# Storing the small inverses of a chunked recurrence matrix by matrix instead of element by element

## The chip, the cores and the metric

The kernel runs on one core of one Trainium2 chip. The metric is the device time of one execution in microseconds (us), taken as the median of several runs. All arithmetic is in float32, or in the rounded float32 form that TensorE also takes.

## The reference

Three stages follow one another. The first is a recurrence over 768 steps for each of 4 x 8 (batch, head) pairs, with a 40 x 40 state:

```python
for t in range(S):                                   # S = 768
    y[:, :, t] = np.einsum('bhd,bhde->bhe', rt, state)
    Sa = np.einsum('bhde,bhe->bhd', state, at)
    state_decay = state * wt[:, :, None, :] - np.einsum('bhd,bhe->bhde', Sa, bt)
    state = state_decay + np.einsum('bhd,bhe->bhde', vt, kt)
```

Then its output, seen as 3072 tokens of width 320, goes through two gated layers: `(sigmoid(x @ w_gate) * (x @ w_val)) @ w_out` with 1536 inner columns, and `h = x @ w_in; (h * sigmoid(1.702 h)) @ w_out` with 2048.

## The kernel before

The recurrence is done in 24 chunks of 32 steps. Within a chunk the dependence of every step on the steps before it is a lower triangular 32 x 32 matrix for each of the 32 (batch, head) pairs. Its inverse turns p (what the state before the chunk and the values contribute) into u for all 32 steps at once. The four batches lie in the four quarters of the 128 partitions; the matrices of two chunks (G = 2, 16 matrices in each quarter) are handled together, and stand in one 128 x 1024 tile.

These inverses are made in the following order. TensorE (PE) forms the products (line 635), VectorE (DVE) masks them into `lkt` (L1028), ScalarE (ACT) negates them into `lc` (L846), and DVE transposes `lc` in blocks of 32 x 32 into `ws` (L1062). GpSimd (POOL) solves in place on `ws` by substitution (L184 and L187). DVE then transposes `ws` into `xt` (L1067), eleven times in the kernel, once in every second chunk. The very first pair of chunks takes a shorter way: POOL solves two halves of 16 rows, `turn_halves` transposes the result twice into the two buffers of `xt` (L938, L939), PE makes the missing corner with `half1` and `half2` (L532, L544), and `join` adds it into `xt` (L955).

`xt` has the shape `[T, 2, C, C]` with T = 128 and C = 32: partition, buffer, and 32 x 32 numbers. In the kernel before, the last two axes are (row t, matrix q): the 32 numbers of one matrix on a partition are 32 words apart. PE reads it in the u block (L591), 32 small products for each chunk, of which each is recorded as two pairs of a weight load and a matmul, so 64 records of each kind:

```python
for h in range(H):
    for i in range(B):
        ins = mm(ps[b_rows(i), X0, ...], xt[b_rows(i), c // G % 2, :, c % G * H + h], head(p_nat[b_rows(i)], h), start=True, stop=True)
ins.then_inc(pe_u, 1)
```

The first operand after the output is the stationary one (loaded as weights, here 32 x 32), the second is streamed (32 x 40). In `half1` and `half2` it is the streamed operand that comes from `xt`.

The order of work on every engine is written out by hand in a loop over chunks (`for c in SLOTS`). On PE one chunk c holds, in this order: L565 (values through `lkt`), a gate product of the first gated layer (L457 to L461, eight products of 128 x 512), L574 (the state through `at`), L582, a contraction (L503 to L508), the u block L591, the transposes of `nat_a` (L446), a val product, more transposes, L623 (the new state, which waits for `wide_vu`, made from u by DVE in L1008), and so on to L684, L697 and L708. So the small products of the recurrence lie between large products of the first gated layer, which runs on earlier chunks' output from chunk 5 on. After chunk 24 PE runs the remainder of that layer and the second one.

On DVE, an odd chunk ends in this order: `svu` (L1055), the transposition L1062, the transposition L1067, `y_nat` (L1072, which waits for PE's L708), a copy (L1076), and `product` (L887), which waits for PE's third val product and releases the gate product of the next chunk on PE. `y_out` (after L1076) is waited for by PE ahead of L582 of the next chunk. L1067 waits for POOL (`solved`) and for the u block that last read the buffer, and releases the u block of the next chunk (`xt_out`).

Of the kernel before, what the change touches and what calls it, by code (L numbers as in the profile page):

```python
# [4 lines left out]
def whole(nc, ctx, ps, r, k, v, w, a, b, w_gate, w_val, w_out, w_in2, w_out2, out, gv_t, wo_t, x2_t, x2_out, stage, x2_stored, moe):  # L5
# [5 lines left out]
    B, H, S, D = r.shape  # L11
# [3 lines left out]
    G = 2  # L15
# [6 lines left out]
    HW = 64  # L22
    W2 = 64 + D
    FB = HD // C
    HALVES, HC = 1, C // 2
# [17 lines left out]
    def sb(name, shape):  # L43
        return buffers.enter_context(nc.sbuf_tensor(name, shape, F32))

    def sem(name):
        return ctx.enter_context(nc.semaphore(name))
# [23 lines left out]
    p_nat = sb("p_nat", [T, HD])  # L71
    y_nat = sb("y_nat", [T, KT * T])
    x_a, x_l, gv, wo, h_hi, h_lo, rest = (moe[n] for n in "x_a x_l gv wo h_hi h_lo rest".split())
    sig, h = moe["pair"][:, 0], moe["pair"][:, 1]
# [3 lines left out]
    ws = ws_all[:, 0:2 * C * C].rearrange("p (n t s) -> p n t s", n=2, s=C)  # L78
    corner = moe["pair"][:, 1, 0:G * H * HC].rearrange("p (q s) -> p q s", s=HC)
    later = sb("later", [T, 1])  # L80
    tmp = sb("tmp", [T, C, C])
    xt = sb("xt", [T, 2, C, C])
# [7 lines left out]
    X0, X1, Y0, Y1 = 0, 1, 2, 3  # L90
    EXPAND, ACC = 4, (5, 6, 7)
    HALF1, HALF2 = 6, 7
# [17 lines left out]
    half_turned, pe_half1, corner_out, pe_half2 = (sem(n) for n in ("half_turned", "pe_half1", "corner_out", "pe_half2"))  # L110
    lc_out, turned, solved, xt_out = sem("lc_out"), sem("turned"), sem("solved"), sem("xt_out")
# [15 lines left out]
    def real(c):  # L127
        return 0 <= c < NC

    def flat(t):  # L130
        return t.rearrange("p a b -> p (a b)")

    def spread_bank(n):
        return EXPAND

    def quarter(i):
        return slice(C * i, C * (i + 1))
# [4 lines left out]
    def b_rows(i):  # L142
        return quarter(i % 2 * 2 + 1 - i // 2)

    def apart(h):
        return h % Q * 2 + h // Q

    def turned_pair(j):
        return j % 2 * 2 + j // 2
# [8 lines left out]
    def upto(eng, s, n):  # L158

        if n > 0:  # L160
            eng.wait_ge(s, min(n, NC))
# [270 lines left out]
    def _(pe):  # L432
        mm = nc.tensor.matmul
        turn = nc.tensor.transpose

        def half(i):
            return slice(64 * i, 64 * i + 64)

        def part(i):
            return slice(64 * i, 64 * i + D)  # L440

        def turn_heads(t, bank):

            cols = flat(t)
            for i in range(H // 2):
                ins = turn(ps[0:W2, bank, i * T:(i + 1) * T], cols[:, i * 2 * HW:i * 2 * HW + W2], ident[:])  # L446
            return ins

        def head(t, h):
            return t[:, h * D:(h + 1) * D]  # L450
# [73 lines left out]
        def half1(m):  # L524

            if m is None:
                return
            pe.wait_ge(half_turned, m + 1)
            for q in range(G * H):
                n, h = m * G + q // H, q % H  # L530
                for i in range(B):
                    ins = mm(ps[b_rows(i), HALF1, q * HC:(q + 1) * HC], lkt[b_rows(i), n % LEAD, h % Z, i // 2 * J + h // Z],  # L532
                             xt[b_rows(i), (m + 1) % 2, 0:HC, q], start=True, stop=True)
            ins.then_inc(pe_half1, 1)

        def half2(m):

            if m is None:
                return
            pe.wait_ge(corner_out, m + 1)  # L540
            for q in range(G * H):
                for i in range(B):
                    upper = slice(b_rows(i).start, b_rows(i).start + HC)
                    ins = mm(ps[upper, HALF2, q * HC:(q + 1) * HC], corner[b_rows(i), q], xt[b_rows(i), m % 2, HC:, q], start=True, stop=True)  # L544
            ins.then_inc(pe_half2, 1)

        pe.wait_ge(consts, 1)
# [1 line left out]
        for c in SLOTS:  # L549
# [4 lines left out]
            if real(c):  # L554
# [7 lines left out]
                for j in range(J):  # L562
                    for z in range(Z):
                        for i in range(B):
                            mm(ps[b_rows(i), X0 + z, j * HW:j * HW + D], lk[k_rows(i), z, i // 2 * J + j], vn[k_rows(i), i // 2, apart(2 * j + z)],  # L565
                               start=j == 0, stop=False, skip_group_check=True)

            gate(here(c, 0))
            if real(c):
                upto(pe, s_done, c)  # L570
                for j in range(J):
                    for i in range(B):
                        for z in range(Z):
                            ins = mm(ps[b_rows(i), X0 + z, j * HW:j * HW + D], an[part(z), j * T + i * C:j * T + (i + 1) * C],  # L574
                                     state[part(z), i % 2 * 2 + i // 2, turned_pair(j), 0:D], start=False, stop=True, skip_group_check=True)
# [5 lines left out]
                for i in range(2 * B):  # L581
                    ins = turn(ps[0:W2, Y0 + i // 4, i % 4 * T:i % 4 * T + W2], flat(state[:, i // 2])[:, i % 2 * 2 * HW:i % 2 * 2 * HW + W2], ident[0:W2, 0:W2])  # L582
# [3 lines left out]
            if real(c):  # L586
                pe.wait_ge(p_out, c + 1)
                pe.wait_ge(xt_out, c // G + 1)
                for h in range(H):
                    for i in range(B):  # L590
                        ins = mm(ps[b_rows(i), X0, apart(h) * HW:apart(h) * HW + D], xt[b_rows(i), c // G % 2, :, c % G * H + h], head(p_nat[b_rows(i)], h),  # L591
                                 start=True, stop=True)
                ins.then_inc(pe_u, 1)
            if real(ca):
# [10 lines left out]
            if real(ca):  # L605
# [5 lines left out]
                for i in range(BP):  # L611
                    ins = turn_heads(wide_kb[:, i], Y0 + i)
                ins.then_inc(pe_kbt, 1)
            if real(c):
# [3 lines left out]
                for j in range(J):  # L618
                    for i in range(BP):
                        for o in range(2):  # L620
                            for z in range(Z):
                                h, col = 2 * j + z, (i * J + turned_pair(j)) * HW
                                ins = mm(ps[part(z), X0 + o, col:col + D], head(kb[half(o), i], h), wide_vu[half(o), i, apart(h), 0:D], start=True, stop=True)  # L623
                ins.then_inc(pe_z, 1)
            gate(here(c, 1))
            if real(ca):
# [3 lines left out]
                for j in range(J):  # L630
                    for i in range(BP):
                        for o in range(2):
                            for z in range(Z):
                                col, b0 = (i * J + j) * C, j * T + (2 * i + o) * C
                                ins = mm(ps[half(o), Y0 + z, col:col + C], kbt[part(z), i, j * T + 64 * o:j * T + 64 * o + 64], at[part(z), ca % LEAD, b0:b0 + C],
                                         start=True, stop=True)
                ins.then_inc(pe_lkb, 1)
            if c < 0:
                half1(halved(c))
            if real(c):  # L640

                pe.wait_ge(s_added, c + 1)
                for i in range(BP):
                    ins = turn_heads(wide_vu[:, i], X0 + i)
# [8 lines left out]
            if real(c - 1):  # L653
# [4 lines left out]
                for i in range(3):  # L658
                    ins = turn(ps[:, Y1, i * T:(i + 1) * T], y_nat[:, i * T:(i + 1) * T], ident[:])
                ins.then_inc(pe_x, 1)  # L660
            if real(ca):
# [3 lines left out]
                for j in range(J):  # L665
                    for z in range(Z):
                        at0 = 3 * T + turned_pair(j) * B
                        ins = mm(ps[part(z), Y1, at0:at0 + B], head(winc[:, ca % WIN], 2 * j + z), pick[:].rearrange("p a b -> p (a b)"), start=True, stop=True)
                ins.then_inc(pe_wc, 1)
            if c >= 0:  # L670
                half1(halved(c))
            else:
                half2(halved(c))
            val(here(c, 1))
            if real(c):
# [3 lines left out]
                for q in range(Q):  # L679
                    for i in range(BP):  # L680
                        for o in range(2):
                            for y in range(Y):
                                col, b0 = (i * Q + q) * C, q * T + (2 * i + o) * C
                                ins = mm(ps[half(o), X0 + y, col:col + C], vut[part(y), i, q * T + 64 * o:q * T + 64 * o + 64], rt[part(y), b0:b0 + C],  # L684
                                         start=True, stop=True)
                ins.then_inc(pe_svu, 1)
            if c >= 0:
                half2(halved(c))
            gate(here(c, 2))
            if real(c):  # L690
# [3 lines left out]
                for y in range(Y):  # L694
                    for q in range(Q):
                        for i in range(B):
                            ins = mm(ps[quarter(i), Y0 + y, q * HW:q * HW + D], rt[part(y), q * T + i * C:q * T + (i + 1) * C],  # L697
                                     turned_state[part(y), (i % 2 * 2 + i // 2) * 2 + q // 2, q % 2], start=q == 0, stop=False, skip_group_check=True)
                ins.then_inc(pe_rs, 1)
            contract(late(here(c, 2)))  # L700
            if real(c):
                pe.wait_ge(svu_out, c + 1)
                pe.wait_ge(pe_rs, c + 1)
                for y in range(Y):
                    for q in range(Q):
                        for i in range(B):
                            rows = half(i % 2)
                            ins = mm(ps[quarter(i), Y0 + y, q * HW:q * HW + D], svu[rows, y, i // 2 * Q + q], head(kb[rows, i // 2], y * Q + q),  # L708
                                     start=False, stop=True, skip_group_check=True)
# [159 lines left out]
    def _(dve):  # L869
        vec = nc.vector  # L870
# [56 lines left out]
        def scale_kb(n):  # L927
            if real(n) and n < BY_PE:
                loaded(dve, ld_kb, 2 * B, n)
                dve.wait_ge(pe_spread, n + 1)  # L930
                vec.tensor_tensor(nat_kb[:, n % KEPT], nat_kb[:, n % KEPT], ps[:, spread_bank(n):spread_bank(n) + BP, 0:HD], ALU.mult).then_inc(kb_scaled, 1)

        def turn_halves(m):

            if m is not None:
                dve.wait_ge(solved, m + 1)
                upto(dve, pe_u, m * G)
                vec.transpose(flat(xt[:, m % 2]), flat(ws[:, m % 2]))  # L938
                vec.transpose(xt[:, (m + 1) % 2], ws[:, m % 2].rearrange("p t s -> p s t")).then_inc(half_turned, 1)  # L939

        def corners(m):

# [7 lines left out]
        def join(m):  # L950

            if m is not None:
                dve.wait_ge(pe_half2, m + 1)
                x = xt[:, m % 2, HC:, 0:G * H].rearrange("p t q -> p q t")
                vec.tensor_tensor(x, x, ps[:, HALF2, 0:G * H * HC].rearrange("p (q t) -> p q t", t=HC), ALU.add).then_inc(xt_out, 1)  # L955

        def turn_w(n):
# [23 lines left out]
        for i in (0, 1, 2, 3, HALF2):  # L981
            ins = vec.memset(ps[:, i], 0.0)
# [8 lines left out]
        for c in SLOTS:  # L991
# [9 lines left out]
            if real(c):  # L1001
# [5 lines left out]
                for i in range(BP):  # L1007
                    ins = vec.scalar_tensor_tensor(wide_vu[:, i, :, 0:D], ps[:, X0].rearrange("p (h e) -> p h e", e=HW)[:, :, 0:D], take_u[:, i:i + 1],  # L1008
                                                   nat_v[:, c % 3, i], ALU.mult, ALU.add)
# [13 lines left out]
            if c < 0:  # L1023
                turn_halves(halved(c))
# [31 lines left out]
            if c >= 0:  # L1056
                join(halved(c))
            if real(ca) and ca % G == G - 1:
                m = ca // G
# [3 lines left out]
            if c % G == G - 1 and HALVES <= c // G + 1 < NB:  # L1063
                m = c // G + 1
                dve.wait_ge(solved, m + 1)
                upto(dve, pe_u, (m - 1) * G)
                vec.transpose(flat(xt[:, m % 2]), flat(ws[:, m % 2])).then_inc(xt_out, 1)  # L1067
            if real(c):
                dve.wait_ge(pe_y, c + 1)
                upto(dve, pe_x, c)  # L1070
# [349 lines left out]
```

## Time and profile before

| | us |
|---|---|
| median of 3 runs | 1172.04 (1171.6 to 1174.96) |
| the profiled execution | 1171.51 |
| its span in the trace | 1169.8 |
| PE busy | 1086.2 (93%) |
| DVE busy | 564.2 (48%) |
| POOL busy | 499.6 (43%) |
| ACT busy | 437.3 (37%) |

The profile is of one execution. Times in it count from the start of the span. PE is the matmul part of TensorE, PEld its weight loads, which run beside it; a matmul's end is modelled, so the start of one group to the start of the next is the safer measure. "L591" is line 591 of the kernel. An entry in square brackets is idle time of the engine ahead of the instruction and what ended it.

### The profile page before, as it was taken

To read this page: it belongs to the slowest core of one execution; us is meant where nothing else is said; L and a number is where in the kernel's file an instruction comes from. 1 tells how busy PE (TensorE), PEld (TensorE's weight loads), DVE (VectorE), ACT (ScalarE), POOL (GpSimd) and SP (SyncE) were. 2 spreads that over 40 slices of the span, in tenths; PEclk is the share of its full clock that TensorE was granted. 3 is DMA by queue.
4 is the path that set the end of the run, shared out by engine and by line. 5 is a ranking of instruction groups with operands and counts; after the bars stand their busy time and mean duration, and the time that the engine had idled before them with its cause. 6 is when DMAs were issued, how large, how long until landed. Compare 5 with 4: busy or idle time off the path is not lost.

```text
span 1169.8 us, 40193 instructions
## 1 busy us (share of the span) xinstructions
PE 1086.2 (93%) x17452; PEld 903.5 (77%) x17452; DVE 564.2 (48%) x824; ACT 437.3 (37%) x738; POOL 499.6 (43%) x793
## 2 busy tenths in 40 slices
PE   3568778999999999999999999999999999999998
PEld 2456666777777777777777777777899999999997
DVE  7545567667545464546444423233434344444343
ACT  2433444444444443344432222243333333333332
POOL 3468886848466667674938100163110101010000
PEclk9567779999999999999999999999999999999999
DMA  6344426676766667666744554695201010100000
GB/s 97 59 66 75 75 55 196 199 202 168 196 184 164 163 163 185 164 164 173 201 128 140 141 159 130 223 320 172 77 1 50 1 49 0 49 0 22 0 22 22
DMA packets 207009, 136.19 MB, mean 116 GB/s; under 512 B 166017, under 2 KB 184193, under 8 KB 206849
## 3 DMA queue, kind: packets, MB, share of 16 engines
q1 hardware_dynamic: 194592, 126.33, 40.8%
q10 hardware_dynamic: 12256, 7.51, 2.5%
q8 instruction: 128, 2.10, 0.7%
q14 instruction: 33, 0.26, 0.1%
HBM read 107.61 MB, written 21.23 MB: 110 GB/s over the span
## 4 chain that ended last, share of the span: by engine, by line
PE 82%; DVE 5%; issue 4%; ACT 3%; DMA 3%; SPq 1%; POOL 1%; ACTq 0%; DVEq 0%; POOLq 0%
PE ps L457 6%; PE ps L446 6%; PE ps L1283 5%; PE ps L1282 5%; PE ps L1281 5%; PE ps L459 5%; PE ps L458 5%; PE ps L1301 4%; PE ps L1300 4%; PE ps L1302 4%; PE ps L503 3%; PE ps L505 2%; PE ps L504 2%; PE ps L461 2%; PE ps L460 2%
## 5 line engine op out<-in xcount | busy, mean ns | idle before, releaser
L187 POOL TENSOR_TENSOR ws<-ws,tmp 128x30 f32<-128x30 f32 (+4 forms) x330 | 196.5, 595 | 25.8
L184 POOL TENSOR_TENSOR tmp<-ws 128x30 f32<-128x30 f32 (+4 forms) x330 | 180.8, 548 | 23.8
L1118 POOL CAST x_a<-x_in 128x1536 f32 (+1 forms) x6 | 8.8, 1474 | 320.4 <-PE ps L1304 190.6
L457 PE MATMUL ps<-x_a,gv 128*128 128x512 f32 x288 | 125.8, 437 | 13.4 <-DVE pair L887 7.2
L1363 DVE TENSOR_TENSOR g<-pair,ps 128x512 f32<-128x512 f32 x96 | 66.0, 688 | 134.7 <-ACT pair L1342 134.7
L1283 PE MATMUL ps<-wo_hi,gv 128*128 128x320 f32 x384 | 118.7, 309 | 0.0
L1282 PE MATMUL ps<-wo_lo,gv 128*128 128x320 f32 x384 | 118.5, 309 | 0.0
L1281 PE MATMUL ps<-wo_hi,gv 128*128 128x320 f32 x384 | 118.2, 308 | 0.0
L459 PE MATMUL ps<-x_a,gv 128*128 128x512 f32 x288 | 114.0, 396 | 0.0
L458 PE MATMUL ps<-x_l,gv 128*128 128x512 f32 x288 | 113.7, 395 | 0.0
L1342 ACT ACTIVATE pair<-ps 128x512 f32<-128x512 f32 x96 | 57.5, 599 | 147.5 <-PE ps L1304 147.5
L1351 DVE TENSOR_TENSOR gv<-g,gv 128x512 fp32r<-128x512 f32 x96 | 70.6, 735 | 65.9 <-ACT gv L1330 65.9
L737 ACT CAST h_hi<-pair 128x512 fp32r<-128x512 f32 x72 | 44.7, 621 | 152.3 <-DVE pair L887 151.9
L887 DVE TENSOR_TENSOR pair<-pair,ps 128x512 f32<-128x512 f32 x72 | 49.5, 688 | 103.9 <-PE ps L461 92.0
L1330 ACT CAST gv<-g 128x512 fp32r<-128x512 f32 x96 | 59.5, 620 | 72.6 <-DVE g L1363 72.6
L893 DVE TENSOR_TENSOR h_lo<-pair,h_hi 128x512 fp32r<-128x512 f32 x72 | 61.8, 858 | 48.1 <-ACT h_hi L737 48.1
L730 ACT ACTIVATE pair<-ps 128x512 f32<-128x512 f32 x72 | 43.0, 597 | 93.2 <-PE ps L461 74.0
L457 PEld LDWEIGHTS ps<-x_a,gv 128*128 128x128 f32 x288 | 54.3, 189 | 28.7 <-issue 16.0
L1301 PE MATMUL ps<-x_l,wi_hi 128*128 (+1 forms) x192 | 75.8, 395 | 0.0
L1300 PE MATMUL ps<-x_a,wi_hi 128*128 (+1 forms) x192 | 75.6, 394 | 0.0
L1281 PEld LDWEIGHTS ps<-wo_hi,gv 128*128 128x128 f32 x384 | 72.1, 188 | 3.7
L1282 PEld LDWEIGHTS ps<-wo_lo,gv 128*128 128x128 f32 x384 | 72.1, 188 | 3.7
(144 smaller groups left out, 2302.4 us busy)
## 6 DMA issues: line engine op xcount, KB each, us to landing
gv<-gv_t SPq DMA_DIRECT2D x60, 768.0 KB, 5.6
wo<-wo_t SPq DMA_DIRECT2D x60, 320.0 KB, 3.3
gv_t<-gv SPq DMA_DIRECT2D x12, 768.0 KB, 3.7
winv_kb<-winv SPq DMA_DIRECT2D x120, 40.0 KB
nat_w<-w_dram SPq DMA_DIRECT2D x96, 40.0 KB, 2.3
nat_v<-v_dram SPq DMA_DIRECT2D x192, 20.0 KB, 2.0
nat_r<-r_dram SPq DMA_DIRECT2D x192, 20.0 KB, 3.3
wo_t<-wo SPq DMA_DIRECT2D x12, 320.0 KB, 4.5
```

Source lines behind the costliest of these rows:

```text
L184: engine.tensor_tensor(tmp[:, 0:below, 0:j], ws[:, j + 1:C, j:j + 1].to_broadcast([T, below, j]), ws[:, j:j + 1, 0:j].to_broadcast([T, bel ...
L187: engine.tensor_tensor(ws[:, j + 1:C, 0:j], ws[:, j + 1:C, 0:j], tmp[:, 0:below, 0:j], ALU.add).then_inc(step, 1)
L446: ins = turn(ps[0:W2, bank, i * T:(i + 1) * T], cols[:, i * 2 * HW:i * 2 * HW + W2], ident[:])
L457: mm(out, hi[:, cols], x_a[:, at0, m], start=m == 0, stop=False)
L458: mm(out, hi[:, cols], x_l[:, at0, m], start=False, stop=False)
L459: mm(out, lo[:, cols], x_a[:, at0, m], start=False, stop=False)
L1281: mm(acc, g_hi[:, f % HB, rows], wo_hi[:, f], start=(f == 0), stop=False)
L1282: mm(acc, g_hi[:, f % HB, rows], wo_lo[:, f], start=False, stop=False)
L1283: ins = mm(acc, g_lo[:, f % HB, rows], wo_hi[:, f], start=False, stop=(f == NF - 1))
L1300: mm(h, wi_hi[:, k, cols], xa[k], start=(k == 0), stop=False)
L1301: mm(h, wi_hi[:, k, cols], xl[k], start=False, stop=False)
L1351: nc.vector.tensor_tensor(g_lo[:, f % HB], g[:, f % 2], g_hi[:, f % HB].bitcast(F32), ALU.subtract).then_inc(s["lo_done"], 1)
```

## The change

The last two axes of `xt` change their meaning from (row, matrix) to (matrix, row). All readers on PE now index the matrix first, so that the 32 rows (16 in the halves) are adjacent words. The transpositions on DVE read what they read before, and write through a view with the axes swapped, so each next number goes 32 words on. `join` reads and writes runs of 16 adjacent words. No instruction, wait or transfer is added or removed, and the sizes of all operands stay.

```diff
@@ half1, PE
-                             xt[b_rows(i), (m + 1) % 2, 0:HC, q], start=True, stop=True)
+                             xt[b_rows(i), (m + 1) % 2, q, 0:HC], start=True, stop=True)
@@ half2, PE
-                    ins = mm(ps[upper, HALF2, q * HC:(q + 1) * HC], corner[b_rows(i), q], xt[b_rows(i), m % 2, HC:, q], start=True, stop=True)
+                    ins = mm(ps[upper, HALF2, q * HC:(q + 1) * HC], corner[b_rows(i), q], xt[b_rows(i), m % 2, q, HC:], start=True, stop=True)
@@ u block, PE
-                        ins = mm(ps[b_rows(i), X0, apart(h) * HW:apart(h) * HW + D], xt[b_rows(i), c // G % 2, :, c % G * H + h], head(p_nat[b_rows(i)], h),
+                        ins = mm(ps[b_rows(i), X0, apart(h) * HW:apart(h) * HW + D], xt[b_rows(i), c // G % 2, c % G * H + h], head(p_nat[b_rows(i)], h),
@@ DVE
+        def by_row(m):
+            return xt[:, m % 2].rearrange("p q t -> p t q")
@@ turn_halves, DVE
-                vec.transpose(flat(xt[:, m % 2]), flat(ws[:, m % 2]))
-                vec.transpose(xt[:, (m + 1) % 2], ws[:, m % 2].rearrange("p t s -> p s t")).then_inc(half_turned, 1)
+                vec.transpose(by_row(m), ws[:, m % 2])
+                vec.transpose(by_row(m + 1), ws[:, m % 2].rearrange("p t s -> p s t")).then_inc(half_turned, 1)
@@ join, DVE
-                x = xt[:, m % 2, HC:, 0:G * H].rearrange("p t q -> p q t")
+                x = xt[:, m % 2, 0:G * H, HC:]
@@ end of an odd chunk, DVE
-                vec.transpose(flat(xt[:, m % 2]), flat(ws[:, m % 2])).then_inc(xt_out, 1)
+                vec.transpose(by_row(m), ws[:, m % 2]).then_inc(xt_out, 1)
```

## Rows read from the trace of the kernel before

**Rows 1.** Busy time by stretch: PE, PEld, DVE, ACT, POOL with counts, clock, DMA share.
```profile
100.00:172.00 72.00, 53.61 (x1913) 44.76 (x1919) 40.88 (x61) 30.01 (x50) 61.04 (x111) 0.72 0.38 71
172.00:305.00 133.00, 126.05 (x2760) 99.81 (x2760) 91.77 (x138) 62.97 (x124) 88.70 (x142) 0.99 0.68 188
305.00:723.00 418.00, 413.42 (x8850) 327.65 (x8849) 201.04 (x296) 155.56 (x253) 236.42 (x401) 1.00 0.61 163
```

**Rows 2.** Timeline of PE, around 358 and 378 us: start, duration, group.
```profile
357.59 1.12 PE L591 MATMUL ps<-p_nat,xt 32*32 32x40 f32 x64
358.64 0.64 PE L446 MATMUL ps<-ident,nat_a 128*104 128x128 f32 x4
...
377.76 0.79 PE L708 MATMUL ps<-nat_kb,svu 64*32 64x40 f32 x64
378.48 0.50 PE L457 MATMUL ps<-x_a,gv 128*128 128x512 f32 x1
```

**Rows 3.** Groups of PE's weight loads between 173 and 720 us, mean ns of one.
```profile
L591 PEld LDWEIGHTS ps<-p_nat,xt 32*32 32x32 f32 x1216 | 19.3, 145 | 7.7 <-issue 6.4 <-ACT p_nat L810 1.2
L565 PEld LDWEIGHTS ps<-nat_v,lkt 32*32 32x32 f32 x1152 | 12.8, 108 | 8.3 <-issue 8.1
```

**Rows 4.** Chain that ended last: its first and last u block at full clock, and L635.
```profile
173.54 1.06 PE ps L591 x64
...
364.82 1.06 PE ps L635 x64
...
702.75 1.05 PE ps L591 x64
```

**Rows 5.** Timeline of PE in the first 130 us: blocks at half clock.
```profile
104.29 1.29 PE L565 MATMUL ps<-nat_v,lkt 32*32 32x40 f32 x64
110.01 1.29 PE L591 MATMUL ps<-p_nat,xt 32*32 32x40 f32 x64
```

**Rows 6.** Busy time by stretch, around the u block at 110 us; the clock is third from the end.
```profile
108.00:111.50 3.50, 3.50 (x113) 3.04 (x101) 0.17 (x2) 1.12 (x2) 3.11 (x7) 0.50 0.25 35
```

**Rows 7.** Groups of DVE by line and shape, mean ns of one.
```profile
L1067 DVE STREAM_TRANSPOSE xt<-ws 128x1024 f32<-128x1024 f32 x11 | 13.3, 1209 | 1.0 <-POOLq L411 1.0
L939 DVE STREAM_TRANSPOSE xt<-ws 128x1024 f32<-128x1024 f32 x1 | 1.9, 1903 | 0.0
L938 DVE STREAM_TRANSPOSE xt<-ws 128x1024 f32<-128x1024 f32 x1 | 1.2, 1228 | 0.0
L955 DVE TENSOR_TENSOR xt<-xt,ps 128x256 f32<-128x256 f32 x1 | 0.6, 601 | 3.6 <-PE ps L544 3.6
L947 DVE TENSOR_TENSOR pair<-ps,later 128x256 f32<-128x256 f32 x1 | 0.4, 425 | 1.6 <-PE ps L532 1.6
```

**Rows 8.** Timeline of DVE at the end of the odd chunk around 318 us.
```profile
319.43 0.49 DVE L1072 TENSOR_TENSOR y_nat<-ps,wex 128x320 f32<-128x320 f32 x1 [0.29 <-PE ps L708]
...
321.46 0.69 DVE L887 TENSOR_TENSOR pair<-pair,ps 128x512 f32<-128x512 f32 x1 [1.26 <-PE ps L461]
```

**Rows 9.** The same at the end of chunk 5, the narrowest place.
```profile
197.06 0.69 DVE L887 TENSOR_TENSOR pair<-pair,ps 128x512 f32<-128x512 f32 x1 [0.62 <-PE ps L461]
```

**Rows 10.** Timeline of DVE where the first pair of inverses is transposed.
```profile
53.25 1.90 DVE L939 STREAM_TRANSPOSE xt<-ws 128x1024 f32<-128x1024 f32 x1
56.60 0.69 DVE L1028 TENSOR_TENSOR lkt<-ps,mask 128x512 f32<-128x512 f32 x1 [1.46 <-PE ps L635]
```

**Rows 11.** Timeline of PE behind it: the two halves.
```profile
56.47 2.26 PE L532 MATMUL ps<-xt,lkt 32*32 32x16 f32 x128
59.34 0.86 PE L544 MATMUL ps<-xt,pair 32*16 32x16 f32 x81
```

**Rows 12.** Chain that ended last, where PE waited for a load.
```profile
294.40 8.66 DMA gv<-gv_t
```

**Rows 13.** Who waited for whom on PE, 173 to 723 us: total, times, longest.
```profile
PE ps L457 <- DVE pair L887: 3.7, 16, 0.6
PE ps L565 <- issue: 1.0, 3, 0.6
```

## The prediction, made before the changed kernel had run

> **What bounds the kernel now.** I read the 40 slices of the page first: early in the kernel PE is both less busy and at a lower granted clock, later it is busy throughout. The table by stretch says it in numbers. From 305 to 723 us PE is busy for 413.4 of 418 us at clock 1.00 (2.4 GHz), from 172 to 305 us for 126 of 133; from 100 to 172 us it is busy for only 53.6 of 72, at a mean clock of 0.72 [rows 1]. So from chunk 5 to the end PE is the bound, and a microsecond taken from any PE block there is a microsecond of the kernel, unless PE then meets a wait. The waits say that it hardly meets any: between 173 and 723 us PE's largest total is 3.7 us on `product` on DVE (L887), in 16 pieces, and waits on issue of L565 are 1.0 us [rows 13]. Before 172 us the work runs from engine to engine, and what is gained on one may be lost to the next. DVE, POOL and ACT are half idle in the mean; DVE's work matters only where PE waits for it.
>
> The change touches two things: the PE blocks that read `xt` (24 u blocks and the two halves), and 13 transpositions and one addition on DVE. Nothing is moved in the order and no wait or transfer is touched, so no queue is passed.
>
> **Part 1: the u block at full clock.** I measure a block from its start to the start of the next group, since the ends are modelled. The u block at 357.59 is followed at 358.64: 1.05 us for 64 pairs of load and matmul. L708, also 64 pairs with 32 stationary columns and 40 streamed ones, takes 378.48 - 377.76 = 0.72 us [rows 2]; L574 and L697 are of about its size and length. L635, with 64 stationary columns, adjacent, takes 1.06 us in the chain, which counts in the same way [rows 4]. So the u block, with 32 columns, costs what 64 adjacent columns cost. Its weight loads show the same: 145 ns in the mean against 108 ns for L565, which has exactly its tile (32 x 32, streaming 32 x 40) and adjacent columns [rows 3]. What sets the u block apart from all the others is the distance of 32 words between its stationary columns. I take the excess as the price of that distance: 1.05 - 0.72 = 0.33 us for each block. No other block of the trace has spaced stationary columns, so the cause is inferred from shape; the bound from the other side is that the spacing costs nothing (0), the upper one is this 0.33 with rounding 0.36.
>
> The chain that ended last holds 18 u blocks from 173.54 to 702.75 us, nearly all at 1.05 to 1.06 us [rows 4]. There are 19 at full clock; the missing one, at 297 us, lies inside an 8.66 us transfer of `gv` that began at 294.40 and for which PE waits [rows 12], and whose start was set earlier. What it gains goes into that wait. Gain: 18 x 0.33 = 5.9 us, all on PE where PE is the bound. What is next in line after the block moves with it: `wide_vu` on DVE starts at the end of the u block, and L623, which needs it, comes later on PE, behind a val product and transposes.
>
> The Trainium skill (SBUF - State Buffer, the note on cachelines) says that successive accesses to one 16-byte line go at full bandwidth and that an access to a new line pays. A spacing of 128 bytes pays at every column by that; the rows agree in direction (1.05 against 0.72 us).
>
> **Part 2: the u block at half clock.** The first five u blocks (chunks 0 to 4) fall in the time at 1.2 GHz: around the one at 110 us the granted clock is 0.50 [rows 6]. There the u block takes 1.29 us and L565, with adjacent columns, also 1.29 [rows 5]. The slower array hides the spacing. Gain 0; from above it is at most 5 x 0.33 = 1.6 us, from below 0. The two halves have `xt` as streamed operand with 16 numbers, at half clock. L532 with 32 stationary columns needs 2.26 us for 128 records (about 16 ns for each), L544 with 16 of them 0.86 us for 81 (about 8.5 ns) [rows 11]. The same spaced stream went twice as fast there, so it isn't what limits L532; L544 ends in a wait on issue. Gain 0, at most 0.5 us.
>
> **Part 3: the transpositions on DVE.** L1067 now writes every next number 32 words on. The trace has two rows for such spacing. L939 reads with it and writes adjacent: 1903 ns, against 1228 for L938 which does neither, so 0.66 ns for each of 1024 numbers [rows 7]. L955 reads and writes with it: 601 ns against 425 for L947 of the same size with adjacent operands, 0.69 ns for each of 256 [rows 7]. So spaced writing costs at most about 0.69 ns a number, and both together cost no more than one. L1067 and L938 go from 1.2 to about 1.9 us (+0.7; from below 0, from above, if writing in a transposition should be dearer than in L955, twice that, +1.4). L939 stays near 1.9 (up to 2.6). L955 falls to about 0.43. DVE's busy time grows by 11 x 0.7 + 0.7 - 0.2 = about 8 us.
>
> Where does that lie? At the end of an odd chunk L1067 is followed by `y_nat`, which waits for PE anyway, and then by `product`, which also waits for PE. In the chunk around 318 us these idle times are 0.29 and 1.26, together 1.55 us [rows 8]; +0.7 uses up the first, makes `y_nat` 0.4 us late and leaves 0.85 us before `product`. PE asks for `y_nat` only ahead of L582 of the next chunk, behind L565, a whole gate product and L574. The narrowest place is chunk 5, where DVE also splits weights: `y_nat` has no idle time ahead of it and `product` only 0.62 us [rows 9], and the chain runs through that `product`. There +0.7 costs 0.1 us (+1.4 costs 0.8). In the chunks before (104 and 146 us) L1067 delays `y_nat` by 0.7 us; PE needs it behind L565 and L574 of the next chunk, of which L565 alone takes 1.29 us [rows 5]. At the very start, L939 ends at 55.15; PE's `half1` starts at 56.47, behind L635, and DVE's own next instruction L1028 has 1.46 us of idle time ahead of it [rows 10, 11]. +0.7 on L938, and up to +0.6 on L939, fit in 1.3 us. Cost of part 3: 0.1 us; if these covers were gone, 0.7 us for each of 12 places, 8.4 us.
>
> The Trainium skill (Vector Engine (DVE) Microarchitecture Reference, on the access granule) has a table in which a destination alone that steps +24 words for every element runs at 2.50 to 2.51 ns instead of 1.05. By that L1067 would be about 2.7 us, and the sum would lose 0.9 us in chunk 5 and nothing elsewhere; the spaced read in this trace (1903 ns for 1024) is cheaper than that.
>
> **The sum.** -5.9 (u at full clock) + 0 (half clock) + 0.1 (chunk 5) = -5.8 us. Against the profiled execution, 1171.5 - 5.8 = 1165.7; the median of the runs is 0.5 us above the profiled one, so 1166.2.
>
> **Rivals.** (a) The spacing is not why the u block is slow. Its tiles sit on the diagonal of the array (the same quarter for rows and outputs), which no other block does; if that, or the way its loads and matmuls follow one another, sets 1.05 us, the gain is 0 and the time is 1171.6 to 1172.5. For it: no other row has spaced stationary columns. Against it: the match with the price of a double number of columns, and L565, which is equal but for the diagonal. 16%.
>
> (b) The gain is there but part of it turns into waits on issue: four dense runs of small blocks stand close on PE (L697, L708, L565, L574, then L591), L565 waits on issue in three chunks up to 0.6 us [rows 13]. A denser u block could bring the same wait behind it. Half of the gain kept: 1169. 12%.
>
> (c) Slower. A spaced write in a transposition is much dearer than in L955, since a block of 32 x 32 drains at once. It decides from the point at which L1067 grows by more than the 1.55 us of cover [rows 8] in each odd chunk from 5 on, nine of them; to outweigh 5.9 us it must take over 1.2 + 1.55 + 5.9/9 = 3.4 us. At 4 times its present time (4.8 us) it would cost 9 x 2.05 + 0.9 = 19 us, less 5.9: 1185. Against it: both rows with spacing give 0.7 ns a number, far below. 4%.
>
> (d) Slower by little: the shifts in the first 172 us, where the clock rises and falls with PE's activity [rows 1, 6], cost 1 to 4 us with (a) true. 3%.
>
> **How the numbers follow.** The forecast (full gain, 5 to 7.5 us, the latter if some blocks at half clock or the halves gain too) has 65%: 1164.5 to 1167.5. With (b) at 12% and an edge for the first stretch the range is 1163.5 to 1170.0; (a), (c) and (d) are outside, about 20%. A difference of 0.3% is 3.5 us, about what a measurement of this kernel can tell from no change. Faster by more: the forecast and a third of (b), 0.69, where the start's uncertainty takes little. Same: (a), the other part of (b) and half of (d): 0.25. Slower: (c) and half of (d), 0.06.
>
> **What would show each step right or wrong.** In the profile after, the u block at full clock should take 0.72 us from its start to the next group's, and its weight loads in the mean 108 ns or so instead of 145; if it stays at 1.05, part 1 is wrong and (a) holds. At half clock it should stay at 1.29. L1067 should be near 1.9 us; `y_nat` in odd chunks begins 0.4 us behind the end of L708 at the tight places, while `product` still waits for PE. If PE's wait for `product` grows clearly over 3.7 us in total, the cover was misread. The distance from one u block to the next in the steady part should fall by 0.33 us. If the blocks shorten as told and the time does not, look at waits of PE on issue and on `gv` loads.

## The result and the profile after

| | kernel before | changed kernel |
|---|---|---|
| median of 8 runs, us | 1174.21 (1171.6 to 1175.19) | 1167.83 (1165.15 to 1171.2) |
| ratio, 95% interval | | 0.9947 (0.9929 to 0.9965) |
| span of the profiled execution, us | 1169.8 | 1166.7 |

The changed kernel is faster by 0.53%, or 6.2 us of 1174.2, with an interval from 4.1 to 8.3 us. The forecast was 5.8 us. The median of 1167.83 us lies within the stated range (1163.5 to 1170.0). Two more comparisons of the same two kernels, told below, gave 0.9965 and 0.9972; the mean of the three is 0.9961, about 4.5 us of 1174.2. So the direction is right, and the gain is a little below the sum.

First the page after: the busy line, and the granted clock in 40 slices.

```profile
PE 1081.5 (93%) x17452; PEld 897.5 (77%) x17452; DVE 574.7 (49%) x824; ACT 437.5 (37%) x738; POOL 498.1 (43%) x793
...
PEclk9866779999999999999999999999999999999999
```

PE is busy 4.7 us less than before and DVE 10.5 us more, with the same counts of instructions. The table by stretch (columns as in [rows 1]):

```profile
100.00:172.00 72.00, 53.55 (x1980) 45.05 (x1978) 44.74 (x65) 32.32 (x55) 60.61 (x110) 0.74 0.36 70
172.00:305.00 133.00, 124.41 (x2759) 98.02 (x2759) 95.53 (x139) 63.38 (x125) 88.58 (x142) 0.99 0.66 188
305.00:723.00 418.00, 412.44 (x8863) 325.63 (x8863) 205.28 (x297) 156.23 (x254) 236.77 (x402) 1.00 0.59 165
```

PE is still the bound from 172 us on. The u block itself, in the chain that ended last at full clock (to be read against [rows 4]):

```profile
504.94 0.72 PE ps L591 x64
533.93 0.72 PE ps L591 x64
563.33 0.72 PE ps L591 x64
```

PE's weight loads between 173 and 720 us (against [rows 3]):

```profile
L591 PEld LDWEIGHTS ps<-p_nat,xt 32*32 32x32 f32 x1216 | 12.8, 106 | 8.4 <-issue 6.5 <-ACT p_nat L810 1.8
L565 PEld LDWEIGHTS ps<-nat_v,lkt 32*32 32x32 f32 x1152 | 12.7, 109 | 7.8 <-issue 7.8
```

and the timeline of PE at half clock (against [rows 5]):

```profile
111.44 1.29 PE L591 MATMUL ps<-p_nat,xt 32*32 32x40 f32 x64
112.67 0.96 PE L446 MATMUL ps<-ident,nat_a 128*104 128x128 f32 x4
```

The u block fell from 1.05 to 0.72 us at full clock, and stayed at 1.29 at half clock (from its start to the next group's 1.22 us before and 1.23 after). A weight load of `xt` now takes what one of `lkt` takes.

The groups of DVE by shape (against [rows 7]; line 938 is now 941, 939 is 942, 955 is 958, 1067 is 1070, and 1072 is 1075):

```profile
L1070 DVE STREAM_TRANSPOSE xt<-ws 128x1024 f32<-128x1024 f32 x11 | 22.0, 1998 | 0.0
...
L942 DVE STREAM_TRANSPOSE xt<-ws 128x1024 f32<-128x1024 f32 x1 | 2.0, 1952 | 0.0
L941 DVE STREAM_TRANSPOSE xt<-ws 128x1024 f32<-128x1024 f32 x1 | 1.9, 1916 | 0.0
...
L958 DVE TENSOR_TENSOR xt<-xt,ps 128x256 f32<-128x256 f32 x1 | 0.4, 421 | 3.3 <-PE ps L544 3.3
```

The transposition grew by 0.8 us. Its surroundings on DVE's timeline, first at the end of chunk 5 (against [rows 9]), then at the end of chunk 9 (against [rows 8]):

```profile
195.32 2.04 DVE L1070 STREAM_TRANSPOSE xt<-ws 128x1024 f32<-128x1024 f32 x1
197.21 0.48 DVE L1075 TENSOR_TENSOR y_nat<-ps,wex 128x320 f32<-128x320 f32 x1
197.72 0.30 DVE L1079 COPY y_nat<-y_nat 128x64 f32<-128x64 f32 x1
197.94 0.68 DVE L887 TENSOR_TENSOR pair<-pair,ps 128x512 f32<-128x512 f32 x1
```

```profile
320.39 2.02 DVE L1070 STREAM_TRANSPOSE xt<-ws 128x1024 f32<-128x1024 f32 x1
322.25 0.48 DVE L1075 TENSOR_TENSOR y_nat<-ps,wex 128x320 f32<-128x320 f32 x1
322.77 0.33 DVE L1079 COPY y_nat<-y_nat 128x64 f32<-128x64 f32 x1
323.88 0.69 DVE L887 TENSOR_TENSOR pair<-pair,ps 128x512 f32<-128x512 f32 x1 [0.79 <-PE ps L461]
```

In chunk 5 `product` (L887) follows the copy at once: nothing is left of the 0.62 us. In chunk 9 `y_nat` no longer waits for PE, but `product` still does, for 0.79 us of the former 1.26. Last, PE's waits between 172 and 720 us (against [rows 13]):

```profile
PE ps L457 <- DVE pair L887: 4.3, 20, 0.6
PE ps L457 <- DMA gv<-gv_t: 2.2, 1, 2.2
PE ps L457 <- ACT pair L730: 1.5, 2, 1.0
```

The wait for `product` grew by 0.6 us in total. The wait for the load of `gv` at chunk 9 (against [rows 12]) grew from 0.8 to 2.2 us: in the chain this load begins at 295.75 and PE's L457 at 304.04.

### The profile page after: what moved, and what is told of

The parts are those of the page before. It is cut to its first block, busy times and chain, and to the rows that moved or that the text cites. A ratio compares the mean times of both kernels' runs of the same rounds, so it can differ in the third digit from the quotient of the medians.

```text
span 1166.7 us, 40193 instructions
## 1 busy us (share of the span) xinstructions
PE 1081.5 (93%) x17452; PEld 897.5 (77%) x17452; DVE 574.7 (49%) x824; ACT 437.5 (37%) x738; POOL 498.1 (43%) x793
## 4 chain that ended last, share of the span: by engine, by line
PE 81%; DVE 6%; issue 4%; ACT 3%; DMA 2%; SPq 2%; POOL 1%; ACTq 0%; DVEq 0%; POOLq 0%
PE ps L457 6%; PE ps L446 6%; PE ps L1286 5%; PE ps L1285 5%; PE ps L1284 5%; PE ps L459 5%; PE ps L458 5%; PE ps L1304 4%; PE ps L1303 4%; PE ps L1305 4%; PE ps L503 3%; PE ps L505 2%; PE ps L504 2%; PE ps L460 2%; PE ps L461 2%
## 5 line engine op out<-in xcount | busy, mean ns | idle before, releaser
L187 POOL TENSOR_TENSOR ws<-ws,tmp 128x30 f32<-128x30 f32 (+4 forms) x330 | 200.2, 607 | 25.9
L184 POOL TENSOR_TENSOR tmp<-ws 128x30 f32<-128x30 f32 (+4 forms) x330 | 175.9, 533 | 23.8
L457 PE MATMUL ps<-x_a,gv 128*128 128x512 f32 x288 | 125.6, 436 | 16.0 <-DVE pair L887 7.8
L887 DVE TENSOR_TENSOR pair<-pair,ps 128x512 f32<-128x512 f32 x72 | 49.5, 687 | 98.5 <-PE ps L461 83.6
L457 PEld LDWEIGHTS ps<-x_a,gv 128*128 128x128 f32 x288 | 54.2, 188 | 31.7 <-issue 17.7
```

What stands on the lines that cost most here:

```text
L184: engine.tensor_tensor(tmp[:, 0:below, 0:j], ws[:, j + 1:C, j:j + 1].to_broadcast([T, below, j]), ws[:, j:j + 1, 0:j].to_broadcast([T, bel ...
L187: engine.tensor_tensor(ws[:, j + 1:C, 0:j], ws[:, j + 1:C, 0:j], tmp[:, 0:below, 0:j], ALU.add).then_inc(step, 1)
L457: mm(out, hi[:, cols], x_a[:, at0, m], start=m == 0, stop=False)
```

## The experiments

Each ratio is to the kernel before, in runs of one group on the same chip, with its 95% interval. There were three groups, on three chips: PE's part alone, DVE's part alone, s = 2 and s = 4; then PE's part again, s = 2 again, the changed kernel again and the late tail; then s = 8, s = 16, the copy and the changed kernel a third time. The edits are against the changed kernel, and cut to the lines that matter.

**PE's part alone.** PE reads adjacent columns, DVE writes as before the change (`join` too, which the cut leaves out). Writer and readers then no longer agree on the layout, so u is made from the wrong numbers; instructions and sizes stay.

```diff
         def by_row(m):
-            return xt[:, m % 2].rearrange("p q t -> p t q")
+            return xt[:, m % 2]
```

> PE reads the inverse with adjacent columns, but DVE still writes it with adjacent words, as in the kernel before (so u is made from the wrong numbers of the inverse; every instruction and size is the same). My theory: u block 0.72 us at full clock, transposition 1.2 us, the whole 5.9 us faster than before, and 0.1 to 1 us faster than the changed kernel. Rival, that the dearer write gives back a good part of the gain: 2 us or more faster than the changed kernel.

Measured 0.9983 (0.9964 to 1.0001); u block 0.72 us, transposition 1204 ns. The blocks are as told, the time is not: slower than expected, and not faster than the changed kernel. Its trace shows a wait of 3.7 us for one load of `gv`. So it was run again:

> As pe_only: PE reads adjacent columns, DVE writes adjacent words (wrong numbers, same work). If DVE's spaced write costs nothing, the time is that of the changed kernel within their noise (ratio to the kernel before about 0.995); if a wait that it causes gives back a part, this one is faster by 2 us or more.

Measured 0.9945 (0.9925 to 0.9965), although its trace has an even longer wait for `gv`:

```profile
PE ps L457 <- DMA gv<-gv_t: 7.1, 1, 7.1
PE ps L457 <- DVE pair L887: 2.9, 11, 0.6
```

The two comparisons of this one kernel differ by 0.0038, which is more than either half interval: a single ratio of this kernel can't tell 2 us. Their mean, 0.9964, is that of the changed kernel (0.9961 in three comparisons). So DVE's longer write costs nothing that can be seen at this resolution.

**DVE's part alone.** The transposition writes with a distance of 32 words, PE reads as before. Here too the two no longer agree on the layout.

```diff
-                        ins = mm(..., xt[b_rows(i), c // G % 2, c % G * H + h], ...
+                        ins = mm(..., xt[b_rows(i), c // G % 2, :, c % G * H + h], ...
```

(and `half1`, `half2` likewise.)

> DVE writes the inverse with 32 words between numbers, but PE reads it as before, with spaced columns (wrong numbers of the inverse again, same instructions and sizes). My theory: u block 1.05 us, transposition 2.0 us, the time 0 to 1 us over that of the kernel before, of which up to 0.9 us in chunk 5. Rival: 2 us or more over it, since y_nat and product come late in other odd chunks too.

Measured 0.9997 (0.998 to 1.0014). u block 1.05 us, transposition:

```profile
L1070 DVE STREAM_TRANSPOSE xt<-ws 128x1024 f32<-128x1024 f32 x11 | 22.0, 1997 | 0.0
```

The first theory holds: 0.8 us more in eleven places changed the time by -0.4 us, with an interval from -2.4 to +1.6, so it doesn't add up to the 8.7 us that it takes.

**The distance between columns.** Matrices are stored in groups of s, so that the columns of one matrix lie s words apart and DVE writes runs of s adjacent words. s = 1 is the changed kernel, s = 32 the one before.

```diff
-    xt = sb("xt", [T, 2, C, C])
+    xt = sb("xt", [T, 2, C // s, C, s])
-                        ins = mm(..., xt[b_rows(i), c // G % 2, c % G * H + h], ...
+                        ins = mm(..., xt[b_rows(i), c // G % 2, (c % G * H + h) // s, :, (c % G * H + h) % s], ...
-            return xt[:, m % 2].rearrange("p q t -> p t q")
+            return xt[:, m % 2].rearrange("p a t b -> p t a b")
```

(`s` stands for the constant `SP_`; the halves, the views of `ws` and `join` follow suit.)

> The inverse is stored in pairs of matrices, so that the columns of one matrix are 2 words apart and DVE writes runs of 2 adjacent words. If only a distance over some words costs: u block 0.72 us, transposition 1.2 us, 0 to 1 us faster than the changed kernel. Rival, that any spacing costs PE the full price: u block 1.05 us, and the time of the kernel before.

> Groups of four matrices: columns of one matrix are 4 words (16 bytes) apart, DVE writes runs of 4. If a column that opens a new 16-byte line is what costs, the u block is at 1.05 us here, the transposition at 1.2 us and the time that of the kernel before. Rival, that the price grows with the distance up to 32 words: u block between 0.72 and 1.05 us.

> Columns of one matrix 8 words apart, DVE writes runs of 8. If the price comes with every column that opens a new 16-byte line, the u block is at 1.05 to 1.1 us from its start to the next group's, as at 4 and at 32 words, and the transposition at 1.2 us. Rival, that the price depends on the distance in another way (4 words were a little dearer than 32): below 0.9 or over 1.2 us.

> Columns 16 words apart, DVE writes runs of 16: the same as for 8 words by the same theory, u block 1.05 to 1.1 us, transposition 1.2 us.

The u block in the chain, from its start to what follows, one row each for s = 2, 4, 8 and 16 (the first lacks two records):

```profile
530.80 0.72 PE ps L592 x62
```

```profile
511.01 1.10 PE ps L592 x64
```

```profile
508.19 1.13 PE ps L592 x64
```

```profile
507.90 1.05 PE ps L592 x64
```

and the groups of its weight loads from 173 to 720 us, in the same order:

```profile
L592 PEld LDWEIGHTS ps<-p_nat,xt 32*32 32x32 f32 x1216 | 12.9, 106 | 8.2 <-issue 6.5 <-ACT p_nat L811 1.5
```

```profile
L592 PEld LDWEIGHTS ps<-p_nat,xt 32*32 32x32 f32 x1216 | 20.3, 150 | 7.9 <-issue 6.3 <-ACT p_nat L811 1.4
```

```profile
L592 PEld LDWEIGHTS ps<-p_nat,xt 32*32 32x32 f32 x1216 | 20.7, 152 | 8.1 <-issue 6.3 <-ACT p_nat L811 1.7
```

```profile
L592 PEld LDWEIGHTS ps<-p_nat,xt 32*32 32x32 f32 x1216 | 19.1, 145 | 7.6 <-issue 6.2 <-ACT p_nat L811 1.3
```

| s, words | 1 | 2 | 4 | 8 | 16 | 32 |
|---|---|---|---|---|---|---|
| u block, us | 0.72 | 0.72 | 1.10 | 1.13 | 1.05 | 1.05 |
| weight load, ns | 106 | 106 | 150 | 152 | 145 | 145 |
| transposition into `xt`, ns | 1998 | 1209 | 1204 | 1208 | 1203 | 1209 |

The tiles are the same in all six, on the diagonal of the array, so the price belongs to the distance alone. It is a step, not a slope: nothing at 2 words, the whole of it from 4 words on, and a little over that at 4 and 8. The write has its own step: only single numbers far apart are slow, pairs are as fast as long runs. Times: s = 2 has a ratio of 0.9959 (0.9935 to 0.9983), s = 4 one of 1.0018 (0.9997 to 1.0038); 8 and 16 ran once each, with 1175.1 and 1175.04 us beside a median of 1174.54 of the kernel before. The Trainium skill (SBUF - State Buffer, the note on cachelines) asks for at least two hits on each 16-byte line; the step between 2 words (two columns in a line) and 4 words (one) agrees with that. The same note also says that one may stride up to 4 fp32 for free; here 4 words cost the full price, 1.10 against 0.72 us, and the measurement decides. The Trainium skill (Vector Engine (DVE) Microarchitecture Reference, the access granule) says that pairs of adjacent words keep the full rate; 1209 ns at s = 2 agrees.

s = 2 has both: the short u block and the short transposition. It was run once more beside the changed kernel.

> Pairs of matrices again. Theory: u block as fast as with adjacent columns and transposition as short as before the change (1.2 us), so 0 to 1 us faster than the changed kernel on the same chip; 2 us or more faster if the transposition's extra 0.8 us is on the path in every odd chunk.

> The changed kernel once more, beside the others of this group on the same chip. Theory (PE gains 5.9 us, DVE gives back at most 1): ratio to the kernel before of 0.995, the distance from one u block to the next at full clock 28.99 us where no wait falls in, as in the first trace. Rival: the first comparison was flattered, and the ratio is nearer to that of pe_only (0.998).

Measured 0.9962 (0.9944 to 0.9979) for s = 2 and 0.9965 (0.9946 to 0.9984) for the changed kernel. They can't be told apart, so taking 0.8 us from DVE's tail again is worth nothing measurable. The second ratio also decides nothing between the two that were named for it, 0.995 and 0.998; both lie in its interval.

**What the cover is worth.** In odd chunks DVE gets 1.7 us more work ahead of `y_nat`.

```diff
                 vec.transpose(by_row(m), ws[:, m % 2]).then_inc(xt_out, 1)
+                upto(dve, pe_x, c)
+                vec.reciprocal(y_nat[:, 0:TAIL], flat(ws[:, m % 2])[:, 0:TAIL]).then_inc(tail, 1)
+                dve.wait_ge(tail, m)
```

(`TAIL` is 256; `y_nat` is overwritten by the next instruction.)

> The changed kernel with an operation of about 1.8 us on DVE more, between the transposition and y_nat in each odd chunk (a reciprocal into y_nat, which is then overwritten). By the idle times of the trace after (0 in chunks 5 and 7, 0.8 to 1.4 in those from 9 to 19, 3.2 in 21) it comes through as 1.8 + 1.8 + 3 x 1.0 + 3 x 0.4 = about 7.5 us over the changed kernel, less up to 0.15 us for each; that is the price if the cover is gone. Rival, that DVE's tail has much more cover than the idle times show: under 2 us. Other rival, that there is no cover: 9 x 1.8 = 16 us.

Measured 0.9992 (0.9972 to 1.0011): 1176.62 us against 1174.4 of the changed kernel in the same group, 2.2 us more. DVE's timeline in chunk 9, and PE's waits from 172 to 720 us:

```profile
325.70 1.70 DVE L1073 RECIPROCAL y_nat<-ws 128x256 f32<-128x256 f32 x1
327.43 0.49 DVE L1079 TENSOR_TENSOR y_nat<-ps,wex 128x320 f32<-128x320 f32 x1
327.95 0.20 DVE L1083 COPY y_nat<-y_nat 128x64 f32<-128x64 f32 x1
328.13 0.69 DVE L888 TENSOR_TENSOR pair<-pair,ps 128x512 f32<-128x512 f32 x1
```

```profile
PE ps L458 <- DVE pair L888: 10.3, 17, 2.5
...
PE ps L458 <- DMA gv<-gv_t: 0.3, 1, 0.3
```

`product` no longer waits for PE anywhere but in the last such chunk, and PE waits for it 10.3 us in all. In the changed kernel of the same group it was 4.5 us, and 4.4 us for `gv`:

```profile
PE ps L457 <- DVE pair L887: 4.5, 19, 0.6
PE ps L457 <- DMA gv<-gv_t: 4.4, 3, 2.2
```

So the cover was read about rightly in size. PE waits 5.8 us more for `product`, where about 7.5 was told (its terms add up to 7.8), less up to 0.15 for each of the eight chunks in it. The time rose by less, 2.2 us, good to about 2 us; by itself it would not exclude the first rival's under 2 us, which the waits do exclude. In this pair of traces the waits for `gv` are 4.1 us shorter with the late tail (10.3 + 0.3 against 4.5 + 4.4 us in all), as if PE, being later, met its loads ready. With one trace of each, and waits for `gv` that differ by more than that between traces of one kind, this is not shown.

**The kernel before, and the changed one a third time.**

> The kernel before, once more, with a trace of its own. It shows what differs between two traces of one kernel. Theory: ratio 1.000 within 0.002, the distance from one u block to the next 29.3 to 29.4 us in most chunks; PE's wait for loads of gv, 0.8 us in the first trace, varies by some us and explains most of the spread. Rival: it stays near 0.8 us here, and the 2.2 to 7.1 us in the traces with the faster u block are the gain given back to these loads.

> The changed kernel a third time, beside the copy of the kernel before. Theory: ratio 0.995, against 1.000 for the copy. Rival, that the loads of gv take back half of the gain: ratio 0.9975 or more.

Measured 1.0003 (0.9988 to 1.0018) for the copy, 0.9972 (0.9957 to 0.9986) for the changed kernel. PE's wait for `gv` in the copy's trace:

```profile
PE ps L457 <- DMA gv<-gv_t: 1.6, 1, 1.6
```

The copy is level, the changed kernel is clear of it, but with 3.3 us, not 5.8. The 0.995 that was told lies outside the interval, the rival's 0.9975 inside. But the rival's reason, that only the faster u block brings long waits for `gv`, doesn't hold: traces with the slow block have 0.8, 1.6, 4.2 (s = 16) and 5.1 us (DVE's part alone).

## Why the prediction was right, and where it was off

**The u block at full clock: right.** 1.05 to 0.72 us, as told from L708. Rival (a), the diagonal tiles, has fallen with the table of distances. (It was said that no other block lies on the diagonal. The halves L532 and L544 do, by their row and output slices; at half clock they settle nothing.)

**Half clock: right.** 1.29 us before and after in the blocks that PE runs through without a pause. The halves gained nothing: the 98 records of L532 ahead of a pause take 1.56 us in the changed kernel and in the copy of the one before, and L544's 81 take 0.86 us in each. (The prediction's 16 and 8.5 ns for one record are 17.7 and 10.6 by the durations shown, which leaves its argument standing.)

**The transpositions: right in kind, a little short.** +0.79 us for L1070 where +0.7 was told, +0.7 for L941, +0.05 for L942, and 421 ns for L958 as told. The Trainium skill (Vector Engine (DVE) Microarchitecture Reference, the access granule) has 2.50 to 2.51 ns for each number when the destination steps by 24 words; the estimate of 2.7 us by that page is too high here, where the write took 2.0.

**Where it lies: right in the main.** DVE's part alone shows no loss. The cover was narrower than told, though. Only chunk 5 was named as narrow, and chunk 7 had 1.31 us of idle time before `product` in the first trace. But in the copy's trace chunk 5 has none and chunk 7 has 0.69, and in all three traces of the changed kernel both have none. What that costs is not clear. PE's wait for `product` is 4.3, 4.5 and 5.3 us in the changed kernel, where 3.7 plus 0.1 was told. It is 3.7 in both traces of the kernel before, 3.2 with the long write alone, and 2.9 to 5.0 in the four traces with a short block and a short write. So the growth can't be put down to the write. At the very start the cover of 1.3 us before `half1` held, with 0.5 us left in the first trace of the changed kernel and 0.05 in the third.

**Rival (b), waits on issue behind the denser block: seen in part.** "Issue" is time in which the profile shows nothing that PE waits for. Most of it lies in the first 172 us, before and after. But between the 11th and the 24th u block PE has 0.3, 0.6, 1.2 and 1.1 us of it in the four traces with the 1.05 us block that the table below lists, 0.8 in the mean. In the seven with the 0.72 us block it has 0.4, 3.2, 1.5, 1.7, 3.4, 1.8 and 1.5, mean 1.9. The clearest place is the 23rd u block, first in DVE's part alone, then in the changed kernel:

```profile
680.35 1.13 PE L591 MATMUL ps<-p_nat,xt 32*32 32x40 f32 x64
```

```profile
680.60 0.40 PE L591 MATMUL ps<-p_nat,xt 32*32 32x40 f32 x21
682.03 0.62 PE L591 MATMUL ps<-p_nat,xt 32*32 32x40 f32 x43 [1.03 <-issue]
```

All seven pause there after 21 records, for 0.21 to 1.31 us; the kernel before does so too, but not with the long write alone or with s = 16. From its start to the next group this block takes 1.67 us in their mean, against 1.31 in the four (1.42, 1.70, 1.05, 1.05). So of this block's 0.33 us nothing is left. Why PE pauses there no trace shows.

**The sum: too large by about a fifth.** The seven comparisons of kernels with the 0.72 us block (changed 0.9947, 0.9965, 0.9972; PE's part alone 0.9983, 0.9945; s = 2: 0.9959, 0.9962) have a mean of 0.9962, 4.5 us where 5.8 were told; each of them alone is good to about 2 us. The term that is too large is "18 x 0.33": it takes for granted that a u block which lies on the chain passes on its whole gain, and puts the waits behind it at nothing. The starts of the u blocks in each trace show where it holds. Worked out from PE's timeline in us (space4, space8 and late_tail, which differ in the block or in DVE's tail, are left out):

| traces | start of the 6th u block | 6th to 11th | 11th to 24th | 24th to the end |
|---|---|---|---|---|
| before | 173.5 | 154.5 | 374.7 | 467.1 |
| before_copy | 172.0 | 154.1 | 375.0 | 466.9 |
| dve_only | 172.4 | 156.7 | 377.7 | 466.5 |
| space16 | 175.3 | 155.7 | 375.6 | 466.7 |
| after | 174.4 | 155.8 | 370.5 | 466.1 |
| after_again | 177.0 | 157.0 | 374.0 | 465.9 |
| after_third | 176.5 | 153.6 | 371.9 | 466.5 |
| pe_only | 176.3 | 156.2 | 372.6 | 467.0 |
| pe_only_again | 174.9 | 160.1 | 373.6 | 465.9 |
| space2 | 174.7 | 152.6 | 371.9 | 466.6 |
| space2_again | 180.3 | 152.2 | 373.5 | 466.8 |

From the 11th to the 24th, 13 distances, the four traces with the 1.05 us block need 375.7 us in the mean and the seven with the 0.72 us block 372.6: 3.2 us less, of 13 x 0.33 = 4.3. Where no wait falls in, most distances are 29.30 to 29.38 us against 28.97 to 29.01, the whole 0.33. The missing 1.1 us is as much as the waits on issue grew by there (0.8 to 1.9), while the waits for `product` stayed (2.9 and 2.9 us in the mean). With four and seven traces that vary by some 4 us this is the likeliest account, not a shown one. From the 6th to the 11th, where the loads of `gv` begin, both need 155.3 us: of 5 x 0.33 = 1.7 us nothing shows, but single traces differ there by 8 us, and a part of it (0.33 for the 10th u block, ahead of the wait for `gv`) had been left out of the sum. PE's waits for `gv` from 172 to 720 us are 0.8, 1.6, 5.1 and 4.2 us in the four traces with the 1.05 us block, and 2.2, 4.4, 1.7, 4.5, 7.1, 1.5 and 3.5 in the seven with the 0.72 us block, 2.9 and 3.6 in the mean. That part of the gain is given back there would be in line with this and with the late tail; it isn't shown, since the spread within one kernel is larger than the difference.

**What stays open.** In the first stretch the three traces whose PE reads exactly as before reach the 6th u block at 172.0 to 173.5 us, the seven with the 0.72 us block at 174.4 to 180.3; but space16, space4 and space8, with a long block, come at 175.3, 178.4 and 174.5. Part of the difference can't come from the change. The first instruction that the change touches is the first transposition into `xt`, and it begins at 50.8 to 52.1 us in the three and at 51.1 to 53.8 us in the seven, 51.2 and 52.7 in the mean. So 1.5 of the 3.7 us between the two means is there before any changed instruction has run. For the rest no row gives a cause: the u blocks without a pause are equally long, PE's waits on issue from 66 to 172 us vary between 14 and 19 us from trace to trace, and a loss of 3 us would leave less than the timed runs show. Whether the change costs something there or the traces happen to fall so was not settled.

## What to carry to other kernels

Before blaming a small matmul's size, compare the distance from one block to the next with that of a block with the same tile shape and adjacent stationary columns; the difference, times the blocks at full clock on a busy PE, is an upper bound of what a new layout brings, and waits that move or grow can give part of it back (here 4.5 of 5.8 us came through). Give the cost to an engine whose next instructions wait anyway, and read that cover at its narrowest place, not at a typical one. Where two engines want opposite orders, storing pairs may serve both: here 2 words apart was as good as adjacent for PE, and runs of 2 as good as long runs for DVE.

## What was not expected of the hardware

- Stationary columns 4 and 8 words apart are dearer than 16 and 32 apart: 1.10 and 1.13 us against 1.05 for the block, 150 and 152 ns against 145 for the load.
- At half clock the distance costs nothing (1.29 us at 32 words, at 1 and for L565, where PE doesn't pause).
- Reading and writing spaced in one transposition (L942, 1918 to 1952 ns in the traces of the changed kernel) costs about what one of them alone does (1903 and 1916 ns).
- The changed kernel gave medians of 1167.8, 1174.4 and 1171.0 us in three groups of runs, the last two on different chips, beside 1174.2, 1177.7 and 1174.5 us for the kernel before. Two traces of one kernel (PE's part alone) have waits of 4.5 and 7.1 us for `gv`; below about 2 us only the blocks in the trace can be told apart here, not the times.
